# Norm sums, token combinations and weight splits of a two-phase MLP kernel put in another order

### What does this kernel compute?

```python
# q, k, v: (1, 6016, 256)
qn, kn = q / (norm(q, axis=1) + 1e-6), k / (norm(k, axis=1) + 1e-6)
a = softmax(kn.transpose(0, 2, 1) @ qn / tau)          # 256 x 256
x = (v @ a).reshape(6016, 256)
h = x @ w_in                                           # 256 -> 2048
y = where(h >= 1, h, where(h <= -1, 0, (h + 1) ** 2 / 4)) @ w_out   # -> 256
xn = y / sqrt(mean(y * y, axis=-1) + 1e-6) * rms_g
out = (silu(xn @ w_gate) * (xn @ w_val)) @ w_out2      # 256 -> 1536 -> 256
```

### What does the change do?

Squares of y are made in place, in one of two `y_sb` buffers, with a store semaphore for each. Only the sums of the first four tiles (eight halves) stay in phase 1; those of the last two tiles are made in tiles 1 and 2 of phase 2 from y loaded again into `y_sums`. The square roots go in three batches in place of four. ScalarE no longer spreads the inverse norms; VectorE's transpose reads them through a broadcast. `wc` set 2 and `wo2` block 1 are prepared in phase 2. `load_x(1)` is issued before the last two stores of y and waits only for the stores before them. The order of several copies, combinations and splits changes.

```diff
-    BATCHES = [(0, 2 * WT - 4), (2 * WT - 4, 2 * WT - 2), (2 * WT - 2, 2 * WT - 1), (2 * WT - 1, 2 * WT)]
+    SUMS1 = 2 * WT - 4
+    BATCHES = [(0, SUMS1 - 2), (SUMS1 - 2, SUMS1 + 2), (SUMS1 + 2, 2 * WT)]
...
# SyncE
+                    sp.wait_ge(y_stored[h], 16 * (WT - 1 if T <= 1 else WT))     # load_x
...
+            def reload_y(i):
+                n, tok = half(i // 2), token(i // 2, i % 2)
+                sp.wait_ge(y_stored[i % 2], 16 * WT)
+                sp.wait_ge(g_used, 2 * N1)
+                sp.wait_ge(means_ready, i)
+                sp.dma_start(y_sums[:, :, 0:n], y_dram[:, :, tok:tok + n]).then_inc(y_reloaded, 16)
...
             load_weights(3)
+            load_x(1)
             store_y(WT - 1, 0)
             store_y(WT - 1, 1)
-            load_x(1)
...
# ScalarE, phase 1
-                if p == 0 and T:
-                    xc_high(T, "p3")
                 spare(s1, "p1", c11_ready, n1, n, n1 % 2, s1_ready)
...
+                if p == 0 and T:
+                    xc_high(T, "p5")
+                if p == 1 and T:
+                    copy_y(T - 1, 1)
                 if n1:
                     g_high(n1 - 1, 1)
...
+                if 1 <= T < WT - 1:
+                    if p in (2, 3):
+                        y_squares(2 * T + p - 4)
+                    if p in (4, 5):
+                        y_squares_high(2 * T + p - 6)
+                    if T == WT - 2 and p == 4:
+                        root_mean_square(0)
+                if last:
+                    if p in (3, 5):
+                        wc_high(p // 2 - 1)
                     if p == 4:
+                        wo2_high(0)
...
# ScalarE, phase 2
+                if T in (1, 2):
+                    if j in (0, 3):
+                        y_squares(SUMS1 + 2 * T - 2 + j // 3)
+                    if j in (1, 4):
+                        y_squares_high(SUMS1 + 2 * T - 2 + j // 3)
+                if r in (1, 3):
+                    wo2_high((r + 1) // 2)
...
+                if r < 4:
+                    wc_high(r + 2)
+                if T in (2, 3) and j == 0:
+                    root_mean_square(T - 1)
...
# VectorE
+                nc.vector.transpose(inv_rms[inv_place(i)][:, 0:n],
+                                    invs[:, i, 0:m].unsqueeze(2).to_broadcast([P, m, 32])).then_inc(inv_ready, 1)
...
# VectorE, last tile of phase 1
+                if last:
+                    if p == 1:
+                        spread_rows(0)
+                        spread_rows(1)
+                    if p in (2, 3):
+                        normalise(p - 2)
                     if p in (2, 5):
+                        wc_sums(p // 4)
+                    if p in (3, 4):
+                        xc_sum(T + 1, 2 * p - 6)
+                        xc_sum(T + 1, 2 * p - 5)
+                    if p in (4, 6):
+                        wc_low(p // 5, 0)
+                    if p in (5, 6):
+                        wc_low(p // 6, 1)
...
# VectorE, phase 2
+                if r < 4:
+                    wc_sums(r + 2)
+                if T == 0:
+                    if j == 1:
+                        spread_rows(first)
+                    if j == 3:
+                        normalise(first)
+                        spread_rows(first + 1)
+                    if j == 4:
+                        wo2_low(2)
+                        normalise(first + 1)
+                    if j == 5:
+                        for i in range(4):
+                            xc_sum(X + 1, i)
```

More of the change, by code:

```diff
@@ L129, in build @@
         g_lo = at("g_lo", GA + 8192, [P, 4, BANK], F32R)
-        y_sb = at("y_sb", YA, [P, CT, BANK])
+        y_sb = [at(f"y_sb{h}", YA + 4096 * h, [P, CT, BANK]) for h in range(2)]
         xs_hi = at("xs_hi", XS, [P, 2, BANK], F32R)
@@ L150, in build @@
         wo2_raw = at("wo2_raw", O2, [P, U2, C])
[L152 to L160, removed]
+        y_sums = at("y_sums", O1 + 12288, [P, CT, BANK])
+        ysum_hi = [at("ysum_hi0", RA + 4096, [P, BANK], F32R), at("ysum_hi1", O2 + 12288, [P, BANK], F32R)]
+        ysum_lo = [at(f"ysum_lo{i}", where + 2048, [P, BANK], F32R) for i, where in enumerate((YA, RA, O1 + 12288))]
+        ssT = [at(f"ssT{i}", where, [P, BANK // 32, 32]) for i, where in enumerate((YA, RA, O1 + 12288))]
+        inv_rms = [at("inv_rms0", VS, [P, BANK]), at("inv_rms1", VS + 2048, [P, BANK]),
+                   at("inv_rms2", O2 + 14336, [P, BANK])]
         eps = small[:, 0:1]
@@ L173, in build, with temporary, sums_place, y_of @@
         rms_gain = small[:, 24:26]
-        def temporaries(b):
+        def temporary(b):
             first, end = BATCHES[b]
-            if b < 2:
-                return [batch[:, t, 0:end - first, :] for t in range(4)]
-            return [compact[:, t:t + 1, 0:half(WT - 1) // 32] for t in range(4)]
+            return batch[:, 0:end - first, 0:half(first // 2) // 32]
+        def sums_place(i):
+            return i % 2 if i < SUMS1 else 2
+        def y_of(i):
+            return y_sb[i % 2] if i < SUMS1 else y_sums
+        def inv_place(i):
+            return min(i, 2)
         def of_batch(table, b):
@@ L255, in build @@
         y_copied = sem("y_copied")
-        y_stored = sem("y_stored")
+        y_stored = [sem(f"y_stored{h}") for h in range(2)]
+        y_reloaded = sem("y_reloaded")
         ysq_ready = sem("ysq_ready")
@@ L367, in _ @@
             load_weights(3)
+            load_x(1)
             store_y(WT - 1, 0)
             store_y(WT - 1, 1)
-            load_x(1)
+            for h in range(2):
+                sp.wait_ge(y_stored[h], 16 * WT)
             load_weights(4)
@@ L373, in _ @@
             for T in range(WT):
+                if T == 0:
+                    reload_y(SUMS1)
+                if T in (1, 2):
+                    reload_y(SUMS1 + 2 * T - 1)
+                if T == 1:
+                    reload_y(SUMS1 + 2)
                 if T + 2 < WT:
@@ L460, in copy_y @@
                 act.wait_ge(g_used, 2 * PAIRS1 * (T + 1) + h - 1)
[L461 to L464, removed]
+                if T:
+                    act.wait_ge(y_stored[h], 16 * T)
+                    act.wait_ge(means_ready, min(2 * T + h - 1, SUMS1))
+                copy(y_sb[h][:, :, 0:n], ps[:, 4 + 2 * h:6 + 2 * h, 0:n]).then_inc(y_copied, 1)
             def y_squares(i):
[L467 to L470, removed]
-                else:
[L472 to L478, removed]
+                n = half(i // 2)
+                if i < SUMS1:
+                    act.wait_ge(y_copied, i + 1)
+                    act.wait_ge(y_stored[i % 2], 16 * (i // 2 + 1))
+                else:
+                    act.wait_ge(y_reloaded, 16 * (i - SUMS1 + 1))
+                y = y_of(i)[:, :, 0:n]
+                nc.scalar.activation(y, y, ACT.Square).then_inc(ysq_ready, 1)
             def y_squares_high(i):
-                n, last = half(i // 2), i // 2 == WT - 1
+                n = half(i // 2)
                 act.wait_ge(ysum_ready, i + 1)
@@ L484, in y_squares_high @@
                     act.wait_ge(ss_filled, i)
-                copy(ysum_hi[last][:, 0:n], ysum[last][:, 0:n]).then_inc(ysum_hi_ready, 1)
+                copy(ysum_hi[i >= SUMS1][:, 0:n], y_of(i)[:, 0, 0:n]).then_inc(ysum_hi_ready, 1)
             def root_mean_square(b):
                 act.wait_ge(means_ready, BATCHES[b][1])
[L489 to L493, removed]
-                                     scale=-2.0).then_inc(rms_ready, 1)
[L496 to L502, removed]
+                nc.scalar.activation(of_batch(invs, b), of_batch(halves, b), ACT.Sqrt,
+                                     scale=-2.0).then_inc(rms_ready, 1)
             def wc_high(j):
@@ L585, in _ @@
                 n = half(T)
-                into = p == PAIRS1 - 1
+                into, last = p == PAIRS1 - 1, T == WT - 1
                 if n1:
                     relu(n1 - 1, 3)
-                if p == 0 and T:
-                    xc_high(T, "p3")
                 spare(s1, "p1", c11_ready, n1, n, n1 % 2, s1_ready)
@@ L622, in _ @@
                     xc_high(T + 1, "p6")
-                    xc_high(T + 1, "p4")
+                if p == 0 and T:
+                    copy_y(T - 1, 0)
                 relu(n1, 2)
[L625 to L631, removed]
-                    if p == 4:
[L633 to L642, removed]
+                if p == 0 and T:
+                    xc_high(T, "p3")
+                if 1 <= T < WT - 1:
[8 more added lines that the diff above has]
+                        wc_high(p // 2 - 1)
+                    if p == 4:
+                        wo2_high(0)
                 if p == PAIRS1 - 2:
                     xc_high(T + 1, "p1")
+                g_high(n1, 0)
+                if p == PAIRS1 - 2:
                     xc_high(T + 1, "p2")
-                g_high(n1, 0)
                 if into:
-                    xc_high(T + 1, "p5")
+                    xc_high(T + 1, "p4")
```

(151 more changed lines are left out.)

109 lines of the change are left out of this document (17 added, 92 removed).

### What did one profiled run look like?

How to read it: one execution, slowest core, us unless ns; L and a number is a source line. 1 busy time by engine, 2 the same in 40 slices (tenths; PEclk the granted TensorE clock), 3 DMA queues, 4 the chain that set the end, 5 groups by cost and what they waited for, 6 DMA issues and landing times.

```text
span 1218.5 us, 15770 instructions
## 1 busy us (share of the span) xinstructions
PE 1148.1 (94%) x5708; PEld 957.9 (79%) x5708; DVE 863.0 (71%) x1261; ACT 797.1 (65%) x1167; POOL 1.0 (0%) x9
## 2 busy tenths in 40 slices
PE   8999999999999999987787999999999999899998
PEld 7857777777777777776666888888888888777997
DVE  5768887786787777767676877667767767567654
ACT  5678887787787887776574556556556546546544
POOL 0000000000000000000000000000000000000000
PEclk9999999999999999998888999999999999999999
DMA  9800202002001000021112002002002001000100
GB/s 342 271 1 1 36 35 36 1 35 35 1 35 31 1 35 1 0 88 52 35 33 84 1 1 69 1 1 70 1 1 70 1 1 65 1 1 1 36 1 31
DMA packets 70975, 46.89 MB, mean 38 GB/s; under 512 B 43122, under 2 KB 61682, under 8 KB 70898
## 3 DMA queue, kind: packets, MB, share of 16 engines
q1 hardware_dynamic: 70898, 45.89, 12.3%
HBM read 33.56 MB, written 12.32 MB: 38 GB/s over the span
## 4 chain that ended last, share of the span: by engine, by line
PE 76%; DVE 10%; ACT 7%; issue 5%; DMA 1%; SPq 0%; ACTq 0%; DVEq 0%
PE ps L1170 14%; PE ps L1171 13%; PE ps L1172 12%; PE ps L1188 6%; PE ps L1189 6%; PE ps L1190 6%; PE ps L1214 5%; PE ps L1216 5%; PE ps L1218 5%; PE ps L1229 3%; DVE h_sb L786 1%; ACT q_sb L443 1%; ACT s L395 1%; ACT g_hi L395 1%; DVE cv L776 1%
## 5 line engine op out<-in xcount | busy, mean ns | idle before, releaser
L395 ACT ACTIVATE s<-ps 128x512 f32<-128x512 f32 (+1 forms) x360 | 206.3, 587 | 41.8 <-PE ps L1172 31.8
L1170 PE MATMUL ps<-xc_hi,wc_hi 128*128 128x512 f32 (+1 forms) x504 | 205.3, 407 | 22.6 <-ACT s L395 11.2
L1171 PE MATMUL ps<-xc_lo,wc_hi 128*128 128x512 f32 (+1 forms) x504 | 199.3, 395 | 0.0
L1172 PE MATMUL ps<-xc_hi,wc_lo 128*128 128x512 f32 (+1 forms) x504 | 198.3, 393 | 0.0
L1214 PE MATMUL ps<-wo_hi,h_hi 128*128 128x256 f32 x564 | 159.3, 282 | 0.0
L1216 PE MATMUL ps<-wo_lo,h_hi 128*128 128x256 f32 x564 | 159.0, 282 | 0.0
L1218 PE MATMUL ps<-wo_hi,h_lo 128*128 128x256 f32 x564 | 158.6, 281 | 0.0
L1188 PE MATMUL ps<-g_hi,wo_hi 128*128 128x512 f32 (+1 forms) x384 | 153.4, 400 | 3.4 <-DVE g_lo L792 3.4
L395 ACT ACTIVATE h_hi<-cg 128x512 fp32r<-128x512 f32 (+1 forms) x144 | 89.0, 618 | 99.3 <-DVE cg L902 94.0
L1170 PE MATMUL ps<-xc_hi,w1c_hi 128*128 128x512 f32 (+1 forms) x288 | 118.1, 410 | 35.9 <-ACT s L395 34.4
L1189 PE MATMUL ps<-g_lo,wo_hi 128*128 128x512 f32 (+1 forms) x384 | 151.6, 395 | 0.0
(11 more groups left out here) (127 smaller groups left out, 1929.5 us busy)
## 6 DMA issues: line engine op xcount, KB each, us to landing
out_dram<-out_sb SPq DMA_DIRECT2D x11, 512.0 KB, 2.9
qk_sb<-in_q_dram SPq DMA_DIRECT2D x10, 512.0 KB, 9.7
qk_sb<-in_k_dram SPq DMA_DIRECT2D x10, 512.0 KB, 10.6
y_scratch<-y_sb SPq DMA_DIRECT2D x10, 512.0 KB, 3.0
xraw<-y_scratch SPq DMA_DIRECT2D x10, 512.0 KB, 4.5
vstage<-in_v_dram SPq DMA_DIRECT2D x64, 64.0 KB, 2.4
wo_raw<-in_moe_w_out_dram SPq DMA_DIRECT2D x7, 512.0 KB, 9.6
w_in_raw<-in_moe_w_in_dram SPq DMA_DIRECT2D x4, 512.0 KB, 12.0
```

What stands on the lines that cost most here:

```text
L395: return nc.scalar.activation(dst, src, ACT.Copy, **kw)
L1170: nc.tensor.matmul(dst, w_h, x_h, start=p in ("p1", "p2", "p7"), stop=False, skip_group_check=True)
L1171: nc.tensor.matmul(dst, w_h, x_l, start=False, stop=False, skip_group_check=True)
L1172: nc.tensor.matmul(dst, w_l, x_h, start=False, stop=True, skip_group_check=True).then_inc(made[p], 1)
```

### How long did it take before?

| what | value |
|---|---|
| time, median of 3 runs | 1221.89 us (1220.23 to 1225.72) |
| profiled execution: its time / its span | 1220.7 / 1218.5 us |
| TensorE matmul busy | 1148.1 us, 94% |
| TensorE weight load busy | 957.9 us, 79% |
| VectorE busy | 863.0 us, 71% |
| ScalarE busy | 797.1 us, 65% |
| mean granted TensorE clock | 0.983 |
| chain that ended last | PE 76%, DVE 10%, ACT 7%, issue 5%, DMA 1% |

### What happened to the run time?

The kernel now needs 5.5% less time.

| what | value |
|---|---|
| time after, median of 4 runs | 1155.98 us (1154.99 to 1156.19) |
| time before beside it, median of 4 runs | 1222.52 us (1220.23 to 1225.72) |
| ratio after to before | 0.9452, 95% interval 0.943 to 0.9475 |
| profiled execution: its time / its span | 1156.19 / 1154.3 us |
| mean granted TensorE clock | 0.994 |

What follows compares the result with a forecast made beforehand. The prediction took TensorE, busy 94% of the span, to bound the kernel. It summed 1221.9 - 16 (passage) - 4 (end) - 1 (phase 1 boundaries) + 1 (added phase 2 work) = 1202 us, range 1184 to 1217.

Steps and rivals of the forecast that it cites:

- Where the time was lost: Passage from phase 1 to 2, 540 to 660 us: 23.5 us TensorE idle plus 15 us clock, about 38 us at stake.
- How much of the passage comes back: Passage from phase 1 to 2: moved work and the earlier load give back 14 to 18 us, taken as 16.
- a fifth: Passage between phases: estimated share of ScalarE's and VectorE's extra work that the change takes out.
- Phase 1's tiles: Tile boundaries of phase 1: reordered steps may give 1 us.
- The load ahead of the stores: Second token tile's load passes last y stores; before, VectorE waited through store (2.9 us) and reload (5.1 us); within the 16 us.
- The end of phase 2: 1040 to 1140 us: TensorE idles 9.4 us during the last tile's norm sums; moving them gives 4 us.
- The added reloads and late sums in phase 2: Phase 2: one more weight set, 4 reloads and second-tile token combinations in one group cost 1 us.
- The way to the other side: First groups of phase 2: VectorE crowded, TensorE waits 10 us more, clock stays down, 1231 us; slower by over 0.5%: 0.07.
- The clock: 540 to 660 us: granted clock 0.87, 0.79 and 0.96, counted as 15 us more at stake; some returns within the 16 us.

### Why the time fell by 66.5 us where 20 were forecast

The main cause is the order of steps on ScalarE and VectorE. Each of them runs its steps in a fixed order, and in the kernel before a step that only prepared norms or later weights stood ahead of the steps that TensorE needed, waiting for something another engine made late in the same group (one pass of the loop; a tile of tokens is eight groups in phase 1 and six in phase 2). With only the order changed at three such places and one load issued earlier, all work kept in its tile, the kernel took 1178.53 us against 1223.23: 44.7 us less, two thirds of the change's 66.5. The four alone brought 18.6 us (the transposes of the norm sums), 13.0 us (the rounding of weights one group later), 7.0 us (norm steps behind the Silu steps) and 5.3 us (the load of y ahead of two stores). How much of the other third comes from work taken out of a tile is open. The lengths of tiles and groups below come from one trace of each kernel.

- Where the time was lost: right for the passage between the phases, which the forecast named with its waits for ScalarE's copies and VectorE's additions and about 38 us of idle and slow clock. The last tile of phase 1 and the first of phase 2 became 29.8 + 9.2 = 39.0 us shorter. But 29.4 us more came from two other stages, of which the forecast expected 5.
- How much of the passage comes back, forecast as 16 us: this is the step that failed most, by 23 us. The forecast took only the share of the engines' extra work that the change moves away, "a fifth" by estimate, and the early load; a fifth of 38 us is under 8, and no sum leads to the 16. Most of the waits did not come from the amount of work. The order edits alone brought the last tile of phase 1 from 109.2 to 89.6 us while VectorE stayed busy 75 to 76 us in it. The remaining 10 us of this tile are not settled: VectorE has 10 us less work there in the changed kernel, and waits went with it. With the sums of one weight set, two roundings and two splits put back into the changed kernel, 2.4 us of VectorE work, the tile took 2.4 us more.
- Phase 1's tiles, forecast as 1 us at their boundaries: this step failed too. It rested on the premise that over most of the kernel the other engines finish in time, and the four middle tiles became 15.9 us shorter. The time was not at the boundaries but in groups 2, 3, 5 and 6 of each tile, two of which (12.5 us each instead of 10.6) held a transpose of a norm sum ahead of the maximum that ScalarE and then TensorE wait for. Moving that transpose and TensorE's sum gave 12.0 us here. TensorE's waits in these tiles, 13.5 us in 12 pieces of at most 1.2 us, were in the trace of before and are each small.
- The load ahead of the stores: right in mechanism. Alone it took 5.1 us out of the second group of phase 2, in which VectorE had waited 4.0 us for this load.
- The end of phase 2, forecast as 4 us: mis-sized, 13.5 us. The forecast saw 9.4 us of idle time and took less than half of it without a reason, while the tile was 13 us longer than those before it (107.9 against 94.5 to 94.9). The idle sum counts low: a matmul of 512 columns is listed as 0.39 us while the next starts after 0.23, so each of the nine gaps hides 0.16 us of itself, and the granted clock of 0.98 in this tile is not in it. With only the norm steps put behind the Silu steps the tile fell by 6.7 us, half of the stage.
- The added reloads and late sums in phase 2, forecast as 1 us against: right. The three tiles there take 285.6 in place of 283.9 us.
- The way to the other side, VectorE crowded in the first groups of phase 2 and 1231 us: this did not happen. VectorE has more work in that tile, 82.3 us for 79.9, and yet the first group fell from 21.1 to 19.1 us and TensorE's idle time in the tile from 9.2 to 2.8 us.
- The clock was rightly counted as part of the stake. In the two tiles around the passage TensorE's idle time fell by 26.4 us and the time of its matmuls by 12.6 us; the granted clock there went from 0.87 and 0.95 to 0.98.

### What carries over to other kernels?

When engines run in fixed order, look for a step off the critical path that waits for another engine's work of the same iteration, and put it a whole iteration behind its producer, or behind the critical steps; the work need not shrink. Price such a change by the lengths of the iterations that hold the step against those that do not, not by busy sums or by the work removed. Add up the small waits of the steady phases too: 29.4 us of the gain here came from stages in which no wait of TensorE was longer than 2.2 us.

### What did the runs show of the hardware?

- A wait of 5.8 us on TensorE is followed by matmuls that start 0.37 us apart instead of 0.20 (448 columns): the granted clock has fallen from 2.4 to 1.2 GHz. From 540 to 660 us before, it averages 0.87, 0.79 and 0.96 of full speed. With the order of steps changed at three places and the load issued earlier, the longest wait in the last tile of phase 1 was 2.2 us and the clock 1.00. So part of the gain at the passage and in the fifth tile of phase 2 (0.98 before) is this clock; in phase 1's tiles 2 to 5 it was 1.00 before and after.
- The half clock also comes or stays out where nothing was edited: with the same order of steps there, the fifth tile of phase 2 took 107.9 us in three traces, one group of it 20.3 us, and 106.3 us in a fourth, the like group 18.8 us.
- A square root between Silu steps costs ScalarE two table loads, one ahead of the square root and one ahead of the next Silu. The trace of before shows 1.28 us for each. The Trainium skill, on the page "ScalarE: Activation LUTs", section "What ACT_TABLE_LOAD costs", gives about 1283 ns for the load, and the trace agrees. Where ScalarE has slack they cost nothing that shows: the fourth tile of phase 2, which holds a square root in the changed kernel and none before, takes 94.5 us against 94.9.
